# Weight pieces moved to the two ends of the attention rounds, an empty first pass, and repeated products in the drain

## The diff under test

Four pieces of w1 are issued before the first attention step, then one piece in each step (before: two and one in turn), and three in each of the last two. TensorE's loop has ten passes; `k` is computed from the pass number `n` and is 0 in passes 0 and 1, and in pass 0 no branch of the body is taken. The drain gets six repeated products in four places, in banks 0 and 2 of PSUM; `turning` now takes the bank and is defined earlier. The calls `turning(x)` further down became `turning(7, x)`.

```diff
--- before.py
+++ after.py
@@ -242,15 +242,16 @@
             sp.dma_start(fixed[:], consts).then_inc(fixed_in, 16)
             load_v(0)
             load_v(1)
-            piece = 0
+            for piece in range(4):
+                load_piece(piece)
             for it in range(G):
                 if it + 2 < G:
                     load_qk(it + 2)
                 if it >= 2:
                     load_v(it)
-                for _ in range(2 - it % 2):
+                for _ in range(1 if it < G - 2 else 3):
+                    piece += 1
                     load_piece(piece)
-                    piece += 1
 
             sp.wait_ge(scored, G)
             load_weight(sp, RS)
@@ -722,6 +723,11 @@
                                         ident[0:QR, 0:QR])
                 last.then_inc(l_turned, 1)
 
+            def turning(bank, times):
+
+                for _ in range(times):
+                    pe.matmul(psum[:, bank, 0:2 * P], ident, fixed[:, 0:2 * P], start=True, stop=True)
+
             def slots_part(odd, bank, i):
 
                 for n in range(NQ):
@@ -749,8 +755,9 @@
                                         Z[:, p, t].rearrange("q h k -> q (h k)"), ident)
                 last.then_inc(p_turned, 1)
 
-            with pe.Fori(0, 9) as k:
-
+            with pe.Fori(0, 10) as n:
+
+                k = (n * 15) // 16
                 m = (k * 15 + 7) // 16
                 done = (k * 3) // 8
                 with pe.If(k >= 1):
@@ -770,7 +777,7 @@
                             turn_logits(done, k * 2 + 1)
                     turn_p(k * 2, 0, m * 4 + 2, m * 2)
 
-                with pe.If(k < 8):
+                with pe.If((n + 7) % 16 >= 8):
                     pe.wait_ge(kw_set, 2)
                     scores(0)
                 with pe.If(k >= 1):
@@ -804,11 +811,13 @@
                     pe.wait_ge(xT_out, G + XT_AHEAD)
                 last = logits_part(lt_bank(B - 1), c)
             last.then_inc(lt_mm, 1)
+            turning(0, 2)
             turn_logits(B, G + XT_AHEAD)
             pe.wait_ge(x_kept, G)
             pe.wait_ge(max_spread, 1)
             pe.matmul(psum[0:QR, 4, 0:NQ * B], fold[0:QR, 0:QR], nm12[0:QR].rearrange("p q b -> p (q b)"),
                       start=True, stop=True).then_inc(max_mm, 1)
+            turning(0, 1)
             pe.wait_ge(d_out, B)
             for i in range(TQ):
                 for h in range(2):
@@ -822,11 +831,13 @@
             pe.wait_ge(tot_folded, 1)
             pe.wait_ge(consts_set, 2)
             pe.matmul(psum[:, 4, NS:2 * NS], ones[0:QR, :], foldt[0:QR, :], start=True, stop=True).then_inc(tot_mm, 1)
+            turning(0, 2)
             pe.wait_ge(joined, B - 1)
             for c in range(DC):
                 last = pe.matmul(psum[:, 3, c * NS:(c + 1) * NS], acc[0:QR, B - 1, c * P:(c + 1) * P],
                                  fold[0:QR, 0:NS], start=True, stop=True)
             last.then_inc(slotT_mm, 1)
+            turning(2, 1)
             pe.wait_ge(slotT_out, 1)
             for grp in range(E // 2 + 1):
                 if grp < E // 2:
...
```

More of the change, by code:

```diff
@@ L863, in _ @@
                 last.then_inc(ct_turned, 1)
-            def turning(times):
-                for _ in range(times):
-                    pe.matmul(psum[:, 7, 0:2 * P], ident, fixed[:, 0:2 * P], start=True, stop=True)
             pe.wait_ge(h1_picked, 4)
@@ L873, in _ @@
                 if n == 2 * E - 2:
-                    turning(3)
+                    turning(7, 3)
                 if n < 2 * E - 1:
@@ L879, in _ @@
                     if n == 2 * E - 1 and c % (FC1 // 2) == 0:
-                        turning(1 + 2 * (c // (FC1 // 2)))
+                        turning(7, 1 + 2 * (c // (FC1 // 2)))
                         pe.wait_ge(w_last[c // (FC1 // 2)], 16)
@@ L885, in _ @@
                 last.then_inc(w_used, 1)
-            turning(2)
+            turning(7, 2)
             pe.wait_ge(y2_out, 1)
@@ L892, in _ @@
             last.then_inc(so_mm, 1)
-            turning(1)
+            turning(7, 1)
             pe.wait_ge(so_out, 1)
@@ L941, in tile @@
                     if isinstance(i, int) and i == 1:
-                        turning(9)
+                        turning(7, 9)
                     pe.wait_ge(uc_ready, i)
```

## What the kernel has to compute

```python
# 1. attention in chunks of 32 positions: each sees 8 memory keys, 16 positions to the left, itself, 8 to the right
for c in range(24):
    scores = scale * q_c @ concat(mem_k, k[l_start:r_end]).T
    a = softmax(scores)
    out[c] = a @ concat(mem_v, v[l_start:r_end])
# 2. soft mixture: 8 experts of 4 slots
logits = x @ phi                         # phi 512 x 32
slot_input = softmax(logits, 0).T @ x    # 32 x 512
h = relu(slot_input[e] @ w1[e])          # w1 8 x 512 x 1024
slot_out[e] = h @ w2[e]                  # w2 8 x 1024 x 512
x = softmax(logits, 1) @ slot_out
# 3. SoLU layer
h = x @ w_in                             # 512 x 1024
solu = h * softmax(h, 1)
out = layernorm(solu) * g_ln @ w_out     # 1024 x 512
```

## Where the time went without the edit

| | |
|---|---|
| median of 3 runs | 346.16 us (345.07 to 346.52) |
| profiled execution | 345.37 us, span 343.4 us |
| TensorE matmul busy | 304.1 us (89%) |
| VectorE busy | 183.0 us (53%) |
| ScalarE busy | 156.3 us (46%) |
| GpSimd busy | 91.9 us (27%) |
| HBM read, written | 63.58 MB, 6.29 MB |

### Profiler output for the unedited kernel

How to read it: one execution, slowest core, us unless ns; L and a number is a source line. 1 busy time by engine, 2 the same in 40 slices (tenths; PEclk the granted TensorE clock), 3 DMA queues, 4 the chain that set the end, 5 groups by cost and what they waited for, 6 DMA issues and landing times.

```text
span 343.4 us, 11283 instructions
## 1 busy us (share of the span) xinstructions
PE 304.1 (89%) x4630; PEld 224.3 (65%) x4630; DVE 183.0 (53%) x296; ACT 156.3 (46%) x264; POOL 91.9 (27%) x229
## 2 busy tenths in 40 slices
PE   1377788888889799999978999999999999999996
PEld 1356666665665323534556888888888888888884
DVE  0356365554743483001697577566756765766540
ACT  1034236355443311400664665665566556655641
POOL 3233354343411000000032224223322432243230
PEclk9999699999999889999999999999999999999999
DMA  7899999999979999999300000100110010001001
GB/s 303 316 319 365 421 361 423 410 388 420 391 253 412 428 407 424 422 420 399 144 0 31 33 31 31 61 31 31 42 49 31 31 59 33 31 31 61 31 31 61
DMA packets 15470, 70.06 MB, mean 204 GB/s; under 512 B 1632, under 2 KB 1760, under 8 KB 14048
## 3 DMA queue, kind: packets, MB, share of 16 engines
q1 hardware_dynamic: 15456, 69.87, 52.0%
HBM read 63.58 MB, written 6.29 MB: 203 GB/s over the span
## 4 chain that ended last, share of the span: by engine, by line
PE 78%; DMA 6%; DVE 5%; issue 5%; ACT 3%; POOL 1%; ACTq 0%; DVEq 0%; POOLq 0%
PE psum L932 37%; DMA qk<-in_qk_dram 6%; PE psum L948 6%; PE psum L664 5%; PE psum L841 5%; PE psum L883 4%; PE psum L706 4%; PE psum L748 3%; PE psum L691 3%; PE psum L913 3%; PE psum L728 2%; PE psum L672 2%; PE psum L868 2%; DVE Wl L598 1%; PE psum L816 1%
## 5 line engine op out<-in xcount | busy, mean ns | idle before, releaser
L932 PE MATMUL psum<-Wh,utH 128*128 128x512 f32 x192 | 77.1, 401 | 2.7 <-DVE utL L590 2.7
L932 PE MATMUL psum<-Wl,utH 128*128 128x512 f32 x192 | 75.0, 391 | 0.0
L932 PE MATMUL psum<-Wh,utL 128*128 128x512 f32 x192 | 74.8, 389 | 0.0
L590 DVE TENSOR_TENSOR utL<-psum,utH 128x512 fp32r<-128x512 f32 x48 | 33.1, 691 | 52.5 <-ACT utH L457 52.5
L441 ACT ACTIVATE e_sb<-psum,negmax 128x1024 f32<-128x1024 f32 x24 | 26.8, 1116 | 39.2 <-DVE negmax L610 39.2
L932 PEld LDWEIGHTS psum<-Wh,utH 128*128 128x128 f32 x192 | 36.1, 188 | 10.1 <-DVE utL L590 3.5
L932 PEld LDWEIGHTS psum<-Wl,utH 128*128 128x128 f32 x192 | 36.0, 188 | 7.7
L932 PEld LDWEIGHTS psum<-Wh,utL 128*128 128x128 f32 x192 | 36.2, 188 | 6.7
L479 DVE TENSOR_REDUCE nmax<-psum 128x12 f32<-128x768 f32 x16 | 15.3, 958 | 38.1 <-PE psum L664 38.1
L664 PE MATMUL psum<-kW,qk 64*32 64x64 f32 x1536 | 20.5, 246 | 16.6 <-issue 8.9
L355 POOL TENSOR_TENSOR st<-ssq,cst 128x1 f32<-128x1 f32 x24 | 4.9, 205 | 103.4 <-ACT junk L461 103.4
(11 more groups left out here) (118 smaller groups left out, 423.4 us busy)
## 6 DMA issues: line engine op xcount, KB each, us to landing
ring<-in_w_dram SPq DMA_DIRECT2D x32, 512.0 KB, 7.4
qk<-in_qk_dram SPq DMA_DIRECT2D x16, 784.0 KB, 6.5
vW<-in_v_dram SPq DMA_DIRECT2D x16, 780.0 KB, 5.9
slot<-in_w_dram SPq DMA_DIRECT2D x6, 2048.0 KB, 11.7
out_dram<-o_sb SPq DMA_DIRECT2D x24, 256.0 KB, 2.0
ring<-in_w_dram SPq DMA_DIRECT2D x1, 2048.0 KB, 13.0
slot<-in_w_dram SPq DMA_DIRECT2D x2, 1024.0 KB, 9.6
w_in_sb<-in_w_in_dram SPq DMA_DIRECT2D x2, 1024.0 KB, 12.9
```

What stands on the lines that cost most here:

```text
L590: dve.tensor_tensor(utL[:, pp, cs, :].rearrange("p c t -> p (c t)"), psum[:, 4 + half, :], utH[:, pp, cs, :].bitcast(F32).rearrange("p c t ...
L932: last = pe.matmul(psum[:, 6 + p, :], a[:, p, c, :], w[:, c, :], start=(c == 0 and a is utH and w is Wh), stop=(c == FC2 - 1 and w is Wl))
```

## Measured

Slower: a run takes 0.81% more time than it did.

| | before | after |
|---|---|---|
| median | 346.44 us (17 runs) | 349.45 us (17 runs) |
| ratio to before | | 1.0081, 95% interval 1.0056 to 1.0106 |
| profiled execution | span 343.4 us | 349.13 us, span 347.2 us |
| TensorE matmul busy | 304.1 us | 302.7 us |

The kernel became 0.8% slower, about 3 us. It was forecast 1% faster. The medians count every execution, while the ratios leave out the few that were over 1.5% slower than the fastest of their kernel, so the two can differ a little.

A forecast was written before the change was run, and what follows sets the result against it. The prediction took weight traffic to bound the kernel until the last expert weight landed. 2.7 us of filled DMA time plus half a microsecond from gates and clock gave 346.2 - 3.2 = 343.0 us, range 339.8 to 346.6.

The forecast's parts named there:

- the empty pass: Start of TensorE's loop: may spare part of the 5.2 us issue wait before the second scores; nothing counted, a data wait follows.
- A kernel bound by its weights until the last one has landed: Whole kernel until the last expert weight: weight traffic sets the time, so only stretches with DMA engines not full give gain.
- The filled stretches: 8 to 18 us and 98 to 108 us, DMA engines not full: moved w1 pieces fill them, 1.0 + 1.7 = 2.7 us.
- The price at the start: Third q/k load behind 2.1 MB of early pieces: its scores start perhaps 3 us later, won back by the eighth round.
- Shorter rounds through fewer bytes: Attention rounds: one piece less every second round takes 0.52 MB, 1.3 us, from ahead of q/k loads, which should shorten attention.
- The drain products: Drain: six repeated products, some 0.3 us each, hold the clock; weight-load gates open up to 3 us earlier, not adding fully.
- The sum: Whole kernel: 2.7 us of filled DMA time plus half a microsecond from gates and clock, 346.2 - 3.2 = 343.0 us.
- The strongest way to the other side: Early pieces delay third and fourth q/k loads, TensorE's clock falls, loss stays: 348.5 us; slower by over 0.5% given 0.12.

## Afterwards

### Why the prediction was wrong

**The main cause of the slowdown: the empty pass of TensorE's loop, which the prediction counted as nothing.** It was said that the pass might spare part of the 5.2 us issue wait before the second scores. In truth it put that wait, 7.7 us long, before the first. Their data were ready at 8.50 us and they began at 16.22 us, released by `issue`, for 7.72 us before. Without the pass, with all the rest of the change kept, the kernel took 347.63 us, ratio 1.0018 (0.9985 to 1.0051); with it 349.45 us, ratio 1.0081 (1.0056 to 1.0106): 0.63% or 2.2 us, with the two intervals some 0.7 to 3.6 us (an estimate that takes them as independent). The pass alone, added to the kernel before, cost 1.76% (1.07 to 2.45, from four runs), 6.1 us.

**Why a late first group costs, and what is not its doing.** The first scores release the third q/k load, and everything in the one load queue stands behind it: it was issued at 17.86 us instead of 9.38, and from 16 to 20 us the DMA engines moved 104 GB/s instead of 293. But the third scores, at 24.50 us for 18.64 before, owe only 2.1 of these 5.9 us to the pass: without it, with the rest of the change kept, they began at 22.41 us. At the sixteenth and last scores the pass still cost 1.1 us (97.15 us with it, 96.08 without), and the profiled spans differ by 1.2 us (347.2 and 346.0). By 108 us 1.9 MB fewer had arrived than in the kernel before, but 1.5 MB of them are missing without the pass too (352 GB/s for 366 over the 108 us, 348 with it).

**The wait itself: TensorE's code.** With the v blocks and the early pieces held back until the first scores were done, and the pass in place, the first scores began at 13.27 us, 2.9 us earlier than in the changed kernel: that part came from the data that stood ahead of the code. Of the 4.7 us that are left after their data were ready, 1.8 us go by until the third 16 KB transfer of kind instruction ends, at 10.4 us, and 2.9 us until the scores begin. What the sequencer does in those 2.9 us the trace doesn't show. In all eight kernels the group that waited began 2.2 to 2.9 us after that transfer's end, which itself moved from 10.4 to 15.1 us. The pass gave the code no head start in the kernel before (the transfer ended at 12.4 us with it alone, 12.3 without); beside the early pieces it brought it 1.6 us forward (13.5 for 15.1), and in both it put the first group behind it. The Trainium skill says in "Runtime: NRT & Kernel Launch", section "Instruction fetch mechanics", that code comes in 16 KiB blocks over a DMA queue of the sequencer's own and that "Branching breaks sequential prefetch". The trace agrees in the form: 16 KB transfers of kind instruction, three of them done before the scores that wait, and an empty pass that does nothing but jump. The section also calls the cost of crossing into the next block mostly hidden; here the stall was 7.7 us.

**A kernel bound by its weights until the last one has landed: this premise failed.** It was said that TensorE runs stand-in products at 158 us while it waits for the last half weight. Those six products are a fixed number in the program, and they show no wait. In the profiled execution of the kernel before TensorE waited for no load from 108 to 172 us, and from 105 to 175 us the chain that ended last has no load in it. DMA time gained ahead of that stretch could not shorten it. In the changed kernel TensorE waited 3.4 us for weights in the same stretch (2.5 + 0.9), and with the pieces alone 3.0 us: the change made late what had been in time.

**The filled stretches, 2.7 us of DMA time: counted as a gain, they were a loss of 1.2 us.** It was said that four pieces at the start and three more at the end lie where the DMA engines were not full, 8 to 18 us and 98 to 108 us, and that filling these is gain. With the pieces alone the first stretch was filled, 394 GB/s for 307, but the next ten microseconds fell from 331 to 284 GB/s. By 28 us 0.3 MB more had arrived than before, and from 28 to 98 us 2.1 MB fewer (366 GB/s for 396): the idle time was moved into the rounds. The price at the start had been put nearly right: the third q/k load stood behind the pieces, and its scores began 3.9 us later (22.54 us for 18.64), where perhaps 3 us were said. What failed is that the rounds would win this back by the eighth. With the pieces alone the eighth scores were still 2.3 us late (49.81 for 47.53) and the sixteenth 1.3 us (96.45 for 95.14). The pieces also held TensorE's code back: the second scores began at 16.57 us for 14.59. Moved pieces alone: ratio 1.0035 (1.0002 to 1.0068), 1.2 us slower.

**Shorter rounds through fewer bytes: the direction was right, the reach was not.** It was said that the DMA engines are full in the rounds at 416 GB/s and that fewer bytes ahead of the q/k loads should shorten the attention. From the fifth scores to the sixteenth, eleven steps, the kernel before took 66.7 us (28.40 to 95.14) and the changed one 63.0 us (34.20 to 97.15); the pieces alone gave 63.9 us. At a mean of 0.26 MB less per step 6.9 us were to be had at 416 GB/s. It was 3.8 us, and of these 2.2 come from four groups of products that ran in the kernel before at a low clock (a mean of 0.83 from 28 to 48 us, 1.00 in the changed kernel), behind the longest wait for a q/k load, 2.4 us at 32 us (1.61 us for 1.16, 1.51 for 0.85, 1.63 for 1.18, 1.54 for 0.87). TensorE's waits for the keys of a loaded q/k block, from 28 to 98 us, fell from 2.8 to 1.3 us, which is the rest. More than these 2.8 us and what the clock lost behind them the bytes could not give back: TensorE was busy for most of the rounds, in the changed kernel for 58.7 of 70 us.

```profile
28.00:98.00 70.00, 58.74 (x2645) 45.21 (x2631) 41.55 (x66) 34.10 (x50) 29.93 (x37) 1.00 0.97 370
```

The DMA share there is 0.97 at 370 GB/s; in the kernel before it was 1.01 at 396. A share near 1.0 in the rounds was thus no proof that the DMA engines set their length.

**The drain products: right in mechanism and gain, their own price was half of the real one.** The clock held at 1.00, its upper level of 2.4 GHz, from 108 to 128 us, where the mean before was 0.83. The slot products took 1.93 us for 3.44 and the first 64 products of w1 7.07 for 8.77, 3.2 us in all. The six repeated products took 3.6 us (1.13 + 0.68 + 1.11 + 0.68), 0.6 us each where 0.3 had been put down, mostly in waits: from the end of the last logits product to the first w1 product it is 7.24 us (114.97 to 122.21) where it was 7.76 (112.84 to 120.60), 0.5 us less although the slot products alone save 1.5. That leaves 2.2 us at TensorE, with the 1.7 us of the w1 products. By themselves the drain products made the kernel 0.34% faster (0.01 to 0.67), 1.2 us for the half microsecond that was counted. That is about half of the 2.2 us; what held the other half back, most likely weights that had not landed, was not tried apart.

**The sum.** The single parts are 1.2 us lost by the pieces and 1.2 us gained by the drain products, which cancel, as the kernel with both and without the pass shows (1.0018). The pass adds 2.2 us to these. Against the forecast, 3.2 us of gain, the kernel came out 2.8 us slower by the ratio. Of this miss of 6 us the pieces make the largest part, 3.9 us (2.7 us of gain counted, 1.2 us of loss measured), and the pass 2.2 us; the drain gave 0.7 us more than was counted. Why the pass costs 2.2 us in this company and 6.1 us alone was not tried apart. The early pieces give the DMA engines 325 GB/s to carry from 8 to 18 us while TensorE waits, against 120 GB/s without them; with the pass alone TensorE's clock also had a mean of 0.88 from 28 to 98 us, for 1.00 in the changed kernel.

**The strongest way to the other side** was named rightly in its first half: the third q/k load held back and the loss not won back. The pieces did 3.8 of the 5.9 us by which the third scores came late, and the pass the rest. No clock fell for it: its mean was 1.00 up to 108 us. The time came out at 349.45 us, close to the 348.5 us given for that case, but with 2.2 us from a pass that this case did not contain, so the agreement is in part luck.

### What to carry to other kernels

A wait whose releaser is `issue` near the first turns of a loop is work of the sequencer: price it as one that will be met somewhere, and ask which group meets it. An extra pass of jumps doesn't prefetch for free; here it moved the wait to the group that releases the loads. A free stretch of the DMA engines can be filled only with loads that nothing urgent, data or code, stands behind. And before a stretch of a transfer stream is worth filling, look whether anything waits for the stream later: the chain that ended last and the waits for loads say so, while a DMA share near 1.0, or a repeated product in front of a weight, does not.

### What the runs showed of the hardware

- A jump-only pass over a loop body that had not been run yet held TensorE until 13.27 us, 4.7 us beyond its data, while the DMA engines carried, from 9 us on, only the rest of one 16 KB transfer of kind instruction and the start of another. It held it until 16.22 us with 5.4 MB of loads issued ahead.
- In eight kernels the group of products that waited for issue began 2.2 to 2.9 us after the end of the third 16 KB transfer of kind instruction, wherever between 10.4 and 15.1 us that end lay.
- From 17 to 114 us, eight passes of the loop, the kernel after shows no further 16 KB transfer of that queue: the wait belonged to the first times through the code alone. The same section of the Trainium skill gives TensorE 128 KiB for code, 2048 instructions; that a loop of this size is not loaded again agrees with it. Which engine that queue serves is not named in the trace.
- The same DMA share stood beside different rates: 0.90 at 307 GB/s (kernel before, 8 to 18 us) and at 330 GB/s (after, 98 to 108 us), 1.01 at 396 GB/s (before, 28 to 98 us) and at 422 GB/s (before, 108 to 150 us).
